# The first twelve products of the first MoE projection in plain fp32, and a copying transfer that waits for g alone

## The chip, the cores and the metric

The kernel runs on one core of a Trainium2 chip. The metric is the device time of one execution in microseconds, the median of several.

## The reference

```python
a2k = softmax(scale * agents @ k.T)          # 49 agents, 12480 keys
x   = softmax(scale * q @ agents.T) @ (a2k @ v)      # 12480 x 128
# first layer: w_in, w_out of 128 x 2048 and 2048 x 128
h = x @ w_in
P = a[0] + a[1] * h + a[2] * h**2 + a[3] * h**3
Q = 1.0 + abs(b[0]) * abs(h) + abs(b[1]) * h**2
g = P / (Q + 1e-06)
x = g @ w_out
# second layer, with its own weights
r = maximum(x @ w_in2, 0.0)
return (s * (r * r) + b2) @ w_out2
```

All inputs and the output are fp32.

## The kernel before

A lead-in of some 57 us turns keys, values and agents into the 49 x 128 product, which is folded into w_in. Then 26 tiles of 480 tokens follow, each in 8 slots; a slot handles two chunks of 128 hidden columns. Every engine walks the same slots in a software pipeline: in slot n TensorE makes the hidden values of slot n, the first projection of slot n - 4 (LAG_OUT1), the second layer's hidden values of slot n - 13 and its projection of slot n - 15, so the second layer starts in slot 13. VectorE and ScalarE turn the hidden values into g. The even chunk of the first projection is one product in plain fp32; the odd one is split into rounded parts: -g rounded (g_neg), the remainder g - round(g) (g_lo), and weights split likewise, in three products. g_lo is made by two transfers: SyncE's queue copies g, then GpSimd's queue adds g_neg onto it. In the first 12 slots GpSimd makes g_neg, later VectorE and ScalarE take turns; the tiles g_neg and g_lo have four buffers.

Of the kernel before, what the change touches and what calls it, by code (L numbers as in the profile page):

```python
# [25 lines left out]
ALU = mybir.AluOpType  # L26
ACT = mybir.ActivationFunctionType
AX_X = mybir.AxisListType.X
F32 = mybir.dt.float32
# [7 lines left out]
TILE = 480  # L37
# [37 lines left out]
COLSUM_SLOT = LAG_HID2 - 8  # L75
NEG_ALONE = 12
BODY = 2 * PAIRS
# [22 lines left out]
def build(nc, qT, kT, v, v_rest, agT, w_in1, w_out1, a, b, w_in2, w_out2, s2, b2, outT):  # L100
    ctx = ExitStack()
    with ctx:
# [115 lines left out]
        ln_ready, inv_ready, g_ready, out1_done = sem("ln_ready"), sem("inv_ready"), sem("g_ready"), sem("out1_done")  # L218
        gneg_ready, lo_begun = [sem("gneg_by_vector"), sem("gneg_by_scalar"), sem("gneg_by_pool")], sem("lo_begun")
        g_copied = [sem(f"g_copied{i}") for i in range(G_BUFS)]  # L220
# [39 lines left out]
        def ring_count(tile, j, lag):  # L260

            return tile(lag, 0) * (16 * PAIRS // G_BUFS) + 16 * ((j - lag) % PAIRS // G_BUFS + 1)

        def neg_made(tile, first, j, lag):

            n = first - lag
            if n < NEG_ALONE:
                return gneg_ready[2], n + 1
            done = tile(lag, 0) * (PAIRS // 2) + (j - lag) % PAIRS // 2 + 1
            if (j - lag) % 2 == 0:  # L270
                return gneg_ready[0], done - NEG_ALONE // 2
            return gneg_ready[1], done - NEG_ALONE // 2

        def neg_engine(first, j):
            return 2 if first - LAG_NEG < NEG_ALONE else (j - LAG_NEG) % 2

# [9 lines left out]
        def _(sp):  # L286
# [63 lines left out]
            def slot(at, at2, tile, first, j):  # L350
                n = first + R_BUFS - 1
                if R_BUFS <= n < Q_STEPS:
                    load_q(n)
                if runs(first, LAG_NEG):
                    gb = (j - LAG_NEG) % G_BUFS

                    sp.wait_ge(*neg_made(tile, first, j, LAG_NEG))
                    sp.dma_start(g_lo[:, gb, :].bitcast(F32), ubuf[:, (j - LAG_NEG) % U_BUFS, 1, :]).then_inc(g_copied[gb], 16)
                if runs(first, LAG_OUT2) and last_of_tile(j, LAG_OUT2):
                    store_y(tile(LAG_OUT2, 0), (j - LAG_OUT2) % BODY // PAIRS)  # L360
# [7 lines left out]
        def _(pe):  # L368
# [95 lines left out]
            def slot(at, at2, tile, first, j):  # L464
# [16 lines left out]
                if runs(first, LAG_OUT1):  # L481
                    po = (j - LAG_OUT1) % PAIRS
                    gb = (j - LAG_OUT1) % G_BUFS
                    pe.wait_ge(g_ready, at(1 - LAG_OUT1))
                    if first == LAG_OUT1:
                        pe.wait_ge(wout1_landed, 16)
                        pe.wait_ge(wout1_hi_ready, 1)
                        pe.wait_ge(wout1_neg_hi_ready, 1)
                        pe.wait_ge(wout1_neg_lo_ready, 1)
                        pe.wait_ge(aw_lo_ready, 4)  # L490
                    if po == 0 and first - LAG_OUT1 >= PAIRS:
                        pe.wait_ge(x1_hi_ready, tile(LAG_OUT1, 0))
                    x = acc1[:, 0:TILE]
                    nc.tensor.matmul(x, wout1_sb[:, 2 * po, :], ubuf[:, (j - LAG_OUT1) % U_BUFS, 0, :], start=(po == 0), stop=False)  # L494
                    pe.wait_ge(*neg_made(tile, first, j, LAG_OUT1))
                    nc.tensor.matmul(x, wout1_neg_hi[:, po, :], g_neg[:, gb, :], start=False, stop=False)  # L496
                    nc.tensor.matmul(x, wout1_neg_lo[:, po, :], g_neg[:, gb, :], start=False, stop=False)  # L497
                    pe.wait_ge(glo_ready[gb], ring_count(tile, j, LAG_OUT1))
                    nc.tensor.matmul(x, wout1_hi[:, po, :], g_lo[:, gb, :], start=False, stop=(po == PAIRS - 1)).then_inc(out1_done, 1)  # L499
                if first < LAG_HID2:  # L500
                    if first < 2:
                        pe.wait_ge(aw_lo_ready, first + 1)
                    if first < Q_STEPS:
                        q_step(first)
                if COLSUM_SLOT <= first < LAG_HID2:
# [57 lines left out]
        def _(act):  # L563
# [47 lines left out]
            nc.scalar.activation(av_sb[LO_ROW:STACK, :], acc1[LO_ROW:STACK, 0:D], ACT.Copy).then_inc(av_odd, 1)  # L611
            act.wait_ge(wout1_landed, 16)
            nc.scalar.activation(wout1_hi[:], wout1_odd, ACT.Copy).then_inc(wout1_hi_ready, 1)
            act.wait_ge(wout1_hi_ready, 1)
            nc.scalar.activation(wout1_neg_hi[:], wout1_hi[:].bitcast(F32), ACT.Copy, scale=-1.0).then_inc(wout1_neg_hi_ready, 1)
            for c in range(4):
# [7 lines left out]
            def slot(at, at2, tile, first, j):  # L624
# [19 lines left out]
                if p == Q_TURN_SLOT and next_tile:  # L644
                    q_take(tile(0, 2), 1 - parity)
                if runs(first, LAG_NEG) and neg_engine(first, j) == 1:
                    act.wait_ge(g_ready, at(1 - LAG_NEG))
                    if first >= LAG_NEG + G_BUFS:
                        act.wait_ge(out1_done, at(1 - LAG_NEG - G_BUFS))
                    nc.scalar.activation(g_neg[:, (j - LAG_NEG) % G_BUFS, :], ubuf[:, (j - LAG_NEG) % U_BUFS, 1, :], ACT.Copy,  # L650
                                         scale=-1.0).then_inc(gneg_ready[1], 1)
# [12 lines left out]
                if p == Q_EXP_SLOT and next_tile:  # L664
                    q_exp(tile(0, 2), tile(0, 1))
                if first < Q_STEPS:
                    q_copy(first)
                if first == 0:
                    act.wait_ge(win2_landed, 16)
                    nc.scalar.activation(win2_hi[:], w_in2_sb[:], ACT.Copy).then_inc(win2_hi_ready, 1)  # L670
                if runs(first, LAG_OUT2) and last_of_tile(j, LAG_OUT2):
                    par = (j - LAG_OUT2) % BODY // PAIRS
                    act.wait_ge(out2_done, at(1 - LAG_OUT2))
                    act.wait_ge(bias2_ready, 1)
                    act.wait_ge(y_stored[par], tile(LAG_OUT2, 0) * 8 + (16 if par == 0 else 8))
                    nc.scalar.activation(y_out[:, par, :], acc2[:, 0:TILE], ACT.Identity, scale=S2,
                                         bias=bias2[:, 0:1]).then_inc(y_out_ready, 1)
# [5 lines left out]
        def _(dve):  # L683
# [101 lines left out]
            def slot(at, at2, tile, first, j):  # L785
                p = j % PAIRS
                next_tile = first // PAIRS + 1 < TILES

                if runs(first, LAG_NEG) and neg_engine(first, j) == 0:
                    gb = (j - LAG_NEG) % G_BUFS  # L790
                    dve.wait_ge(g_ready, at(1 - LAG_NEG))
                    if first >= LAG_NEG + G_BUFS:
                        dve.wait_ge(out1_done, at(1 - LAG_NEG - G_BUFS))
                    nc.vector.tensor_scalar(g_neg[:, gb, :], ubuf[:, (j - LAG_NEG) % U_BUFS, 1, :], -1.0, None,
                                            ALU.mult).then_inc(gneg_ready[0], 1)
# [41 lines left out]
        def _(pool):  # L837
# [24 lines left out]
            q_rest(1)  # L862
            pool.wait_ge(wout1_hi_ready, 1)
            nc.gpsimd.tensor_tensor(wout1_neg_lo[:], wout1_hi[:].bitcast(F32), wout1_odd, ALU.subtract).then_inc(wout1_neg_lo_ready, 1)

            def slot(at, at2, tile, first, j):
                p = j % PAIRS
                next_tile = first // PAIRS + 1 < TILES
                if runs(first, LAG_SQ):
                    r = rbuf[:, (j - LAG_SQ) % R_BUFS]  # L870
                    pool.wait_ge(relu_ready, at(1 - LAG_SQ))
                    if first <= SLOTS:
                        if neg_engine(first, j) == 1:
                            pool.wait_ge(g_ready, at(-1))
                        else:
                            pool.wait_ge(*neg_made(tile, first, j, LAG_NEG))
                    nc.gpsimd.tensor_tensor(r, r, r, ALU.mult).then_inc(sq_ready, 1)  # L877
                if W2_SPLIT_SLOT <= first < W2_SPLIT_SLOT + 2:
# [4 lines left out]
                                            ALU.subtract).then_inc(win2_lo_ready, 1)  # L883
                if runs(first, LAG_NEG) and neg_engine(first, j) == 2:
                    gb = (j - LAG_NEG) % G_BUFS
                    pool.wait_ge(g_ready, at(1 - LAG_NEG))
                    if first >= LAG_NEG + G_BUFS:
                        pool.wait_ge(out1_done, at(1 - LAG_NEG - G_BUFS))
                    nc.gpsimd.tensor_scalar(g_neg[:, gb, :], ubuf[:, (j - LAG_NEG) % U_BUFS, 1, :], -1.0, None,  # L889
                                            ALU.mult).then_inc(gneg_ready[2], 1)  # L890
                if runs(first, LAG_NEG):
                    gb = (j - LAG_NEG) % G_BUFS
                    pool.wait_ge(g_copied[gb], ring_count(tile, j, LAG_NEG))
                    pool.sem_inc(lo_begun, 1)
                    nc.gpsimd.dma_start(g_lo[:, gb, :].bitcast(F32), g_neg[:, gb, :].bitcast(F32),  # L895
                                        accum_op=ALU.add).then_inc(glo_ready[gb], 16)
# [40 lines left out]
```

## Time and profile before

| | before |
|---|---|
| time, median of 3 (us) | 1213.0 |
| lowest to highest (us) | 1212.33 to 1213.03 |
| profiled execution, its own time (us) | 1215.61 |
| its span in the profile (us) | 1213.8 |
| TensorE matmul busy | 98% |
| VectorE busy | 88% |
| ScalarE busy | 89% |
| GpSimd busy | 55% |
| chain that ended last: TensorE | 85% |

The span is the time between the first and the last record of the core; the shares are of the span. "Busy" counts the time in which an engine executes an instruction. The chain that ended last is followed back from the last instruction, at each step to what released it. PE is TensorE, DVE VectorE, ACT ScalarE, POOL GpSimd, SP SyncE.

### The profile page before, as it was taken

To read this page: it belongs to the slowest core of one execution; us is meant where nothing else is said; L and a number is where in the kernel's file an instruction comes from. 1 tells how busy PE (TensorE), PEld (TensorE's weight loads), DVE (VectorE), ACT (ScalarE), POOL (GpSimd) and SP (SyncE) were. 2 spreads that over 40 slices of the span, in tenths; PEclk is the share of its full clock that TensorE was granted. 3 is DMA by queue.
4 is the path that set the end of the run, shared out by engine and by line. 5 is a ranking of instruction groups with operands and counts; after the bars stand their busy time and mean duration, and the time that the engine had idled before them with its cause. 6 is when DMAs were issued, how large, how long until landed. Compare 5 with 4: busy or idle time off the path is not lost.

```text
span 1213.8 us, 15707 instructions
## 1 busy us (share of the span) xinstructions
PE 1185.5 (98%) x4609; PEld 808.5 (67%) x4609; DVE 1071.3 (88%) x1131; ACT 1081.3 (89%) x1325; POOL 665.5 (55%) x521
## 2 busy tenths in 40 slices
PE   8879899999999999999999999999999999999998
PEld 2667666666666666666666666666666666666665
DVE  2699999999999999999999999999999999999940
ACT  4478899999999999999999999999999999999963
POOL 0154555556556556655655565565566556556565
PEclk9879999999999999999999999999999999999999
DMA  8945343434433443343343343334433434433430
GB/s 299 347 131 149 94 97 98 98 98 98 97 101 94 105 97 97 97 98 101 95 103 97 97 97 97 100 96 104 97 97 97 97 97 98 104 97 98 98 82 16
DMA packets 68805, 132.42 MB, mean 109 GB/s; under 512 B 7785, under 2 KB 64937, under 8 KB 66857
## 3 DMA queue, kind: packets, MB, share of 16 engines
q0 software_dynamic: 29952, 51.13, 23.7%
q1 hardware_dynamic: 38824, 80.95, 17.8%
q8 instruction: 14, 0.23, 0.1%
q14 instruction: 15, 0.11, 0.0%
HBM read 23.42 MB, written 6.39 MB: 25 GB/s over the span
## 4 chain that ended last, share of the span: by engine, by line
PE 85%; DVE 3%; DMA 3%; issue 3%; POOL 3%; ACT 3%; SPq 0%; ACTq 0%; DVEq 0%; POOLq 0%
PE acc L552 26%; PE acc L494 12%; PE hid L524 7%; PE hid L525 7%; PE hid L526 7%; PE hid L479 7%; PE hid L478 7%; PE acc L499 3%; PE acc L497 3%; PE acc L496 3%; DMA g_lo<-work 2%; POOL g_neg L889 1%; PE acc L412 1%; PE hid L388 1%; DVE work L831 1%
## 5 line engine op out<-in xcount | busy, mean ns | idle before, releaser
L877 POOL TENSOR_TENSOR work<-work 128x960 f32<-128x960 f32 x208 | 372.1, 1789 | 185.2 <-DVE work L831 93.3
L552 PE MATMUL acc<-work,wout_sb 128*128 128x480 f32 x832 | 368.3, 565 | 0.0
L895 POOL DMA_DIRECT2D g_lo<-g_neg x208 | 183.9, 884 | 288.2 <-DMA g_lo<-work 274.8
L801 DVE TENSOR_TENSOR work<-work,hid 128x960 f32<-128x960 f32 x208 | 238.9, 1149 | 36.7 <-ACT work L635 33.7
L813 DVE SCALAR_TENSOR_TENSOR work<-work,coef_den 128x960 f32<-128x960 f32 x208 | 269.1, 1294 | 0.0
L831 DVE SCALAR_TENSOR_TENSOR work<-work,coef 128x960 f32<-128x960 f32 x208 | 252.3, 1213 | 16.9 <-ACT work L663 16.9
L806 DVE SCALAR_TENSOR_TENSOR work<-work,coef,hid 128x960 f32<-128x960 f32 x208 | 252.4, 1214 | 6.5
L660 ACT ACTIVATE work<-hid 128x960 f32<-128x960 f32 x208 | 205.3, 987 | 42.9 <-PE hid L526 42.9
L478 PE MATMUL hid<-q_att,aw_hi 113*128 113x480 f32 x416 | 224.5, 540 | 3.7 <-DVE work L806 3.7
L552 PEld LDWEIGHTS acc<-work,wout_sb 128*128 128x128 f32 x832 | 157.0, 189 | 102.4 <-issue 89.0
L635 ACT ACTIVATE work<-hid,coef 128x960 f32<-128x960 f32 x208 | 225.2, 1083 | 0.0
L655 ACT ACTIVATE work<-work 128x960 f32<-128x960 f32 x208 | 212.3, 1021 | 3.8 <-DVE work L813 3.8
L663 ACT ACTIVATE work<-work 128x960 f32<-128x960 f32 x208 | 213.0, 1024 | 0.4
L631 ACT ACTIVATE work<-hid 128x960 f32<-128x960 f32 x208 | 204.9, 985 | 4.7 <-PE hid L479 4.1
L494 PE MATMUL acc<-work,wout_sb 128*128 128x480 f32 x416 | 202.9, 569 | 0.0
L524 PE MATMUL hid<-x_hi,win_hi 128*128 128x480 f32 x416 | 171.9, 413 | 0.1
L479 PE MATMUL hid<-q_att,aw_lo 113*128 113x480 f32 x416 | 159.3, 383 | 0.0
L525 PE MATMUL hid<-x_lo,win_hi 128*128 128x480 f32 x416 | 158.8, 382 | 0.0
L526 PE MATMUL hid<-x_hi,win_lo 128*128 128x480 f32 x416 | 158.3, 380 | 0.0
L496 PE MATMUL acc<-g_neg,wout_neg_hi 128*128 128x480 f32 x208 | 157.2, 756 | 0.0
L478 PEld LDWEIGHTS hid<-q_att,aw_hi 113*128 113x128 f32 x416 | 79.0, 190 | 47.3 <-issue 36.2
L479 PEld LDWEIGHTS hid<-q_att,aw_lo 113*128 113x128 f32 x416 | 79.5, 191 | 43.6 <-issue 36.1
(104 smaller groups left out, 1180.0 us busy)
## 6 DMA issues: line engine op xcount, KB each, us to landing
g_lo<-work SPq DMA_DIRECT2D x208, 240.0 KB, 2.2
g_lo<-g_neg POOLq DMA_DIRECT2D x208, 240.0 KB, 3.2
outT<-y_out SPq DMA_DIRECT2D x26, 240.0 KB, 2.0
work<-v SPq DMA_DIRECT2D x6, 1024.0 KB, 7.1
work<-qT SPq DMA_DIRECT2D x12, 480.0 KB, 3.9
work<-kT SPq DMA_DIRECT2D x5, 1024.0 KB, 5.3
w_in_sb<-w_in SPq DMA_DIRECT2D x2, 1024.0 KB, 11.9
wout_sb<-w_out SPq DMA_DIRECT2D x2, 1024.0 KB, 8.9
```

Source lines behind the costliest of these rows:

```text
L478: nc.tensor.matmul(h, aw_hi[:, cols], q_att[:, parity, :], start=True, stop=False)
L479: mm = nc.tensor.matmul(h, aw_lo[:, cols], q_att[:, parity, :], start=False, stop=True)
L494: nc.tensor.matmul(x, wout1_sb[:, 2 * po, :], ubuf[:, (j - LAG_OUT1) % U_BUFS, 0, :], start=(po == 0), stop=False)
L524: nc.tensor.matmul(h, win2_hi[:, cols], x_hi, start=True, stop=False)
L525: nc.tensor.matmul(h, win2_hi[:, cols], x_lo, start=False, stop=False)
L526: nc.tensor.matmul(h, win2_lo[:, cols], x_hi, start=False, stop=True).then_inc(h2_ready, 1)
L552: mm = nc.tensor.matmul(acc2[:, 0:TILE], wout2_sb[:, 2 * po + c, :], rbuf[:, (j - LAG_OUT2) % R_BUFS, c, :], start=(po == 0 and c == 0), s ...
L801: nc.vector.tensor_tensor(u, u, h, ALU.mult).then_inc(v_ready, 1)
L806: nc.vector.scalar_tensor_tensor(out=u, in0=u, scalar=A1, in1=h, op0=ALU.add, op1=ALU.mult).then_inc(w_ready, 1)
L813: nc.vector.scalar_tensor_tensor(out=q, in0=y, scalar=B_RATIO, in1=y, op0=ALU.add, op1=ALU.mult).then_inc(den1_ready, 1)
L831: nc.vector.scalar_tensor_tensor(out=u, in0=u, scalar=A0, in1=q, op0=ALU.add, op1=ALU.mult).then_inc(g_ready, 1)
L877: nc.gpsimd.tensor_tensor(r, r, r, ALU.mult).then_inc(sq_ready, 1)
```

## The change

In slots whose first projection belongs to the first twelve (PLAIN = 12), the odd chunk is one plain fp32 product, with no g_neg and no g_lo. From the thirteenth on the split form is used; GpSimd makes no g_neg any more. The copying transfer waits for g and, since it no longer waits for the g_neg that did so, for the product that last read its g_lo buffer. The split of w_out1 moves from before the slots into slots 3, 4 and 5. The loop steps_of yields the same steps as before. is_split is new and stands in the diff.

```diff
@@ -73,7 +73,8 @@
 LAG_SQ = LAG_HID2 + 1
 LAG_OUT2 = 15
 COLSUM_SLOT = LAG_HID2 - 8
-NEG_ALONE = 12
+PLAIN = 12
+W1_SPLIT_SLOT = 3
 BODY = 2 * PAIRS
 LEAD = 2 * BODY
 K_RING = 3
@@ -259,20 +260,21 @@
 
         def ring_count(tile, j, lag):
 
-            return tile(lag, 0) * (16 * PAIRS // G_BUFS) + 16 * ((j - lag) % PAIRS // G_BUFS + 1)
-
-        def neg_made(tile, first, j, lag):
-
-            n = first - lag
-            if n < NEG_ALONE:
-                return gneg_ready[2], n + 1
-            done = tile(lag, 0) * (PAIRS // 2) + (j - lag) % PAIRS // 2 + 1
-            if (j - lag) % 2 == 0:
-                return gneg_ready[0], done - NEG_ALONE // 2
-            return gneg_ready[1], done - NEG_ALONE // 2
-
-        def neg_engine(first, j):
-            return 2 if first - LAG_NEG < NEG_ALONE else (j - LAG_NEG) % 2
+            return tile(lag, 0) * (16 * PAIRS // G_BUFS) + (16 * ((j - lag) % PAIRS // G_BUFS + 1) - 16 * PLAIN // G_BUFS)
+
+        def neg_made(tile, j, lag):
+
+            done = tile(lag, 0) * (PAIRS // 2) + ((j - lag) % PAIRS // 2 + 1 - PLAIN // 2)
+            return gneg_ready[(j - lag) % 2], done
+
+        def is_split(first, lag):
+
+            return lag + PLAIN <= first < SLOTS + lag
+
+        def steps_of(first):
+            if first + 1 == min(LAG_HID2, Q_STEPS):
+                return range(first, Q_STEPS)
+            return range(first, first + 1) if first < min(LAG_HID2, Q_STEPS) else range(0)
 
         def runs(first, lag):
 
@@ -351,10 +353,14 @@
                 n = first + R_BUFS - 1
                 if R_BUFS <= n < Q_STEPS:
                     load_q(n)
-                if runs(first, LAG_NEG):
+                if is_split(first, LAG_NEG):
                     gb = (j - LAG_NEG) % G_BUFS
-
-                    sp.wait_ge(*neg_made(tile, first, j, LAG_NEG))
+                    product = counted(at(1 - LAG_NEG))
+                    if first >= LAG_NEG + PLAIN + G_BUFS:
+                        freed = counted(at(1 - LAG_NEG - G_BUFS))
+                        sp.wait_ge(out1_done, freed)
+                        sp.sem_inc(lo_free, 1)
+                    sp.wait_ge(g_ready, product)
                     sp.dma_start(g_lo[:, gb, :].bitcast(F32), ubuf[:, (j - LAG_NEG) % U_BUFS, 1, :]).then_inc(g_copied[gb], 16)
                 if runs(first, LAG_OUT2) and last_of_tile(j, LAG_OUT2):
                     store_y(tile(LAG_OUT2, 0), (j - LAG_OUT2) % BODY // PAIRS)
@@ -484,24 +490,30 @@
                     pe.wait_ge(g_ready, at(1 - LAG_OUT1))
                     if first == LAG_OUT1:
                         pe.wait_ge(wout1_landed, 16)
+                        pe.wait_ge(aw_lo_ready, 4)
+                    if first == LAG_OUT1 + PLAIN:
                         pe.wait_ge(wout1_hi_ready, 1)
                         pe.wait_ge(wout1_neg_hi_ready, 1)
                         pe.wait_ge(wout1_neg_lo_ready, 1)
-                        pe.wait_ge(aw_lo_ready, 4)
                     if po == 0 and first - LAG_OUT1 >= PAIRS:
                         pe.wait_ge(x1_hi_ready, tile(LAG_OUT1, 0))
-                    x = acc1[:, 0:TILE]
-                    nc.tensor.matmul(x, wout1_sb[:, 2 * po, :], ubuf[:, (j - LAG_OUT1) % U_BUFS, 0, :], start=(po == 0), stop=False)
-                    pe.wait_ge(*neg_made(tile, first, j, LAG_OUT1))
-                    nc.tensor.matmul(x, wout1_neg_hi[:, po, :], g_neg[:, gb, :], start=False, stop=False)
-                    nc.tensor.matmul(x, wout1_neg_lo[:, po, :], g_neg[:, gb, :], start=False, stop=False)
-                    pe.wait_ge(glo_ready[gb], ring_count(tile, j, LAG_OUT1))
-                    nc.tensor.matmul(x, wout1_hi[:, po, :], g_lo[:, gb, :], start=False, stop=(po == PAIRS - 1)).then_inc(out1_done, 1)
+                    x, u = acc1[:, 0:TILE], ubuf[:, (j - LAG_OUT1) % U_BUFS]
+                    nc.tensor.matmul(x, wout1_sb[:, 2 * po, :], u[:, 0, :], start=(po == 0), stop=False)
+                    if is_split(first, LAG_OUT1):
+                        pe.wait_ge(*neg_made(tile, j, LAG_OUT1))
+                        nc.tensor.matmul(x, wout1_neg_hi[:, po, :], g_neg[:, gb, :], start=False, stop=False)
+                        nc.tensor.matmul(x, wout1_neg_lo[:, po, :], g_neg[:, gb, :], start=False, stop=False)
+                        pe.wait_ge(glo_ready[gb], ring_count(tile, j, LAG_OUT1))
+                        nc.tensor.matmul(x, wout1_hi[:, po, :], g_lo[:, gb, :],
+                                         start=False, stop=(po == PAIRS - 1)).then_inc(out1_done, 1)
+                    else:
+                        nc.tensor.matmul(x, wout1_sb[:, 2 * po + 1, :], u[:, 1, :],
+                                         start=False, stop=(po == PAIRS - 1)).then_inc(out1_done, 1)
                 if first < LAG_HID2:
                     if first < 2:
                         pe.wait_ge(aw_lo_ready, first + 1)
-                    if first < Q_STEPS:
-                        q_step(first)
+                    for n in steps_of(first):
+                        q_step(n)
                 if COLSUM_SLOT <= first < LAG_HID2:
 
                     if first == COLSUM_SLOT:
@@ -609,10 +621,6 @@
             act.wait_ge(consts_ready, 5)
             act.wait_ge(v_used, VCHUNKS + 1)
             nc.scalar.activation(av_sb[LO_ROW:STACK, :], acc1[LO_ROW:STACK, 0:D], ACT.Copy).then_inc(av_odd, 1)
-            act.wait_ge(wout1_landed, 16)
-            nc.scalar.activation(wout1_hi[:], wout1_odd, ACT.Copy).then_inc(wout1_hi_ready, 1)
-            act.wait_ge(wout1_hi_ready, 1)
-            nc.scalar.activation(wout1_neg_hi[:], wout1_hi[:].bitcast(F32), ACT.Copy, scale=-1.0).then_inc(wout1_neg_hi_ready, 1)
             for c in range(4):
                 act.wait_ge(aw_ready, c + 1)
                 nc.scalar.activation(aw_hi[:, c * BANK:(c + 1) * BANK], aw_banks[c], ACT.Copy).then_inc(aw_hi_ready, 1)
@@ -643,9 +651,9 @@
                     nc.scalar.activation(x1_hi[:, par, :], acc1[:, 0:TILE], ACT.Copy).then_inc(x1_hi_ready, 1)
                 if p == Q_TURN_SLOT and next_tile:
                     q_take(tile(0, 2), 1 - parity)
-                if runs(first, LAG_NEG) and neg_engine(first, j) == 1:
+                if is_split(first, LAG_NEG) and (j - LAG_NEG) % 2 == 1:
                     act.wait_ge(g_ready, at(1 - LAG_NEG))
-                    if first >= LAG_NEG + G_BUFS:
+                    if first >= LAG_NEG + PLAIN + G_BUFS:
                         act.wait_ge(out1_done, at(1 - LAG_NEG - G_BUFS))
                     nc.scalar.activation(g_neg[:, (j - LAG_NEG) % G_BUFS, :], ubuf[:, (j - LAG_NEG) % U_BUFS, 1, :], ACT.Copy,
                                          scale=-1.0).then_inc(gneg_ready[1], 1)
@@ -663,11 +671,17 @@
                     nc.scalar.activation(q, q, ACT.Exp, scale=-1.0).then_inc(inv_ready, 1)
                 if p == Q_EXP_SLOT and next_tile:
                     q_exp(tile(0, 2), tile(0, 1))
-                if first < Q_STEPS:
-                    q_copy(first)
+                for n in steps_of(first):
+                    q_copy(n)
                 if first == 0:
                     act.wait_ge(win2_landed, 16)
                     nc.scalar.activation(win2_hi[:], w_in2_sb[:], ACT.Copy).then_inc(win2_hi_ready, 1)
+                if first == W1_SPLIT_SLOT:
+                    act.wait_ge(wout1_landed, 16)
+                    nc.scalar.activation(wout1_hi[:], wout1_odd, ACT.Copy).then_inc(wout1_hi_ready, 1)
+                if first == W1_SPLIT_SLOT + 2:
+                    act.wait_ge(wout1_hi_ready, 1)
+                    nc.scalar.activation(wout1_neg_hi[:], wout1_hi[:].bitcast(F32), ACT.Copy, scale=-1.0).then_inc(wout1_neg_hi_ready, 1)
                 if runs(first, LAG_OUT2) and last_of_tile(j, LAG_OUT2):
                     par = (j - LAG_OUT2) % BODY // PAIRS
                     act.wait_ge(out2_done, at(1 - LAG_OUT2))
@@ -786,10 +800,10 @@
                 p = j % PAIRS
                 next_tile = first // PAIRS + 1 < TILES
 
-                if runs(first, LAG_NEG) and neg_engine(first, j) == 0:
+                if is_split(first, LAG_NEG) and (j - LAG_NEG) % 2 == 0:
                     gb = (j - LAG_NEG) % G_BUFS
                     dve.wait_ge(g_ready, at(1 - LAG_NEG))
-                    if first >= LAG_NEG + G_BUFS:
+                    if first >= LAG_NEG + PLAIN + G_BUFS:
                         dve.wait_ge(out1_done, at(1 - LAG_NEG - G_BUFS))
                     nc.vector.tensor_scalar(g_neg[:, gb, :], ubuf[:, (j - LAG_NEG) % U_BUFS, 1, :], -1.0, None,
                                             ALU.mult).then_inc(gneg_ready[0], 1)
@@ -860,8 +874,6 @@
 
             q_divide(1)
             q_rest(1)
-            pool.wait_ge(wout1_hi_ready, 1)
-            nc.gpsimd.tensor_tensor(wout1_neg_lo[:], wout1_hi[:].bitcast(F32), wout1_odd, ALU.subtract).then_inc(wout1_neg_lo_ready, 1)
 
             def slot(at, at2, tile, first, j):
                 p = j % PAIRS
@@ -870,10 +882,10 @@
                     r = rbuf[:, (j - LAG_SQ) % R_BUFS]
                     pool.wait_ge(relu_ready, at(1 - LAG_SQ))
                     if first <= SLOTS:
-                        if neg_engine(first, j) == 1:
+                        if is_split(first, LAG_NEG) and (j - LAG_NEG) % 2 == 0:
+                            pool.wait_ge(*neg_made(tile, j, LAG_NEG))
+                        else:
                             pool.wait_ge(g_ready, at(-1))
-                        else:
-                            pool.wait_ge(*neg_made(tile, first, j, LAG_NEG))
                     nc.gpsimd.tensor_tensor(r, r, r, ALU.mult).then_inc(sq_ready, 1)
                 if W2_SPLIT_SLOT <= first < W2_SPLIT_SLOT + 2:
                     half = slice((first - W2_SPLIT_SLOT) * FF // 2, (first - W2_SPLIT_SLOT + 1) * FF // 2)
@@ -881,17 +893,16 @@
                     pool.wait_ge(u_ready, at(1))
                     nc.gpsimd.tensor_tensor(win2_lo[:, half], w_in2_sb[:, half], win2_hi[:, half].bitcast(F32),
                                             ALU.subtract).then_inc(win2_lo_ready, 1)
-                if runs(first, LAG_NEG) and neg_engine(first, j) == 2:
+                if first == W1_SPLIT_SLOT + 1:
+                    pool.wait_ge(wout1_hi_ready, 1)
+                    pool.wait_ge(u_ready, at(1))
+                    nc.gpsimd.tensor_tensor(wout1_neg_lo[:], wout1_hi[:].bitcast(F32), wout1_odd, ALU.subtract).then_inc(wout1_neg_lo_ready, 1)
+                if is_split(first, LAG_NEG):
                     gb = (j - LAG_NEG) % G_BUFS
-                    pool.wait_ge(g_ready, at(1 - LAG_NEG))
-                    if first >= LAG_NEG + G_BUFS:
-                        pool.wait_ge(out1_done, at(1 - LAG_NEG - G_BUFS))
-                    nc.gpsimd.tensor_scalar(g_neg[:, gb, :], ubuf[:, (j - LAG_NEG) % U_BUFS, 1, :], -1.0, None,
-                                            ALU.mult).then_inc(gneg_ready[2], 1)
-                if runs(first, LAG_NEG):
-                    gb = (j - LAG_NEG) % G_BUFS
+                    pool.wait_ge(*neg_made(tile, j, LAG_NEG))
+                    pool.sem_inc(lo_begun, 1)
                     pool.wait_ge(g_copied[gb], ring_count(tile, j, LAG_NEG))
-                    pool.sem_inc(lo_begun, 1)
+                    pool.sem_inc(lo_next, 1)
                     nc.gpsimd.dma_start(g_lo[:, gb, :].bitcast(F32), g_neg[:, gb, :].bitcast(F32),
                                         accum_op=ALU.add).then_inc(glo_ready[gb], 16)
                 if p == Q_SUM_SLOT and next_tile:
```

## Rows read from the trace of the kernel before

**Rows 1.** Chain that ended last, 90 to 260 us: start us, us, what.

```profile
113.16 1.48 POOL g_neg L889
...
118.36 1.49 POOL g_neg L889
...
132.66 0.77 PE acc L499
...
137.24 0.81 PE acc L494 x2
```

**Rows 2.** Waits from 66 to 134 us: in total, times, longest.

```profile
PE acc L499 <- DMA g_lo<-g_neg: 9.9, 7, 3.4
```

**Rows 3.** Windows: stretch, length, busy PE, PEld, DVE, ACT, POOL (instructions), clock, DMA share, GB/s.

```profile
140.00:182.00 42.00, 42.00 (x155) 28.64 (x154) 40.59 (x43) 39.60 (x49) 24.65 (x19) 1.00 0.40 97
```

**Rows 4.** Timeline of VectorE, 104 to 112 us: start us, us, what.

```profile
103.25 1.22 DVE L806 SCALAR_TENSOR_TENSOR work<-work,coef,hid 128x960 f32<-128x960 f32 x1
...
107.83 1.22 DVE L806 SCALAR_TENSOR_TENSOR work<-work,coef,hid 128x960 f32<-128x960 f32 x1
```

More of the change, by code:

```diff
@@ L218, in build @@
         ln_ready, inv_ready, g_ready, out1_done = sem("ln_ready"), sem("inv_ready"), sem("g_ready"), sem("out1_done")
-        gneg_ready, lo_begun = [sem("gneg_by_vector"), sem("gneg_by_scalar"), sem("gneg_by_pool")], sem("lo_begun")
+        gneg_ready, lo_begun, lo_free, lo_next = [sem("gneg_by_vector"), sem("gneg_by_scalar")], sem("lo_begun"), sem("lo_free"), sem("lo_next")
         g_copied = [sem(f"g_copied{i}") for i in range(G_BUFS)]
```

## Prediction

> Where the change acts, the kernel is bound by one chain of GpSimd and transfers. For each of the first twelve slots GpSimd writes the negated rounding (g_neg), a transfer copies g, and GpSimd issues the adding transfer before it starts on the next rounding: the two starts of g_neg are 5.20 us apart, and the chain runs this way until TensorE takes it over at 132.66 us [rows 1]. TensorE waits 9.9 us for the g_lo tiles in that stretch [rows 2]. From 140 us on TensorE is busy without a gap [rows 3], so what the lead-in saves stays saved to the end, and what the later part of the change (the copy no longer waits for the rounding) shortens lies off the path: I price it at zero.
>
> Removed: GpSimd's rounding and both transfers for twelve slots. The pace should then be VectorE's. Its four long operations repeat every 4.58 us when nothing holds them [rows 4]; with its small softmax operations I call it 4.75 us. The slots gain about 0.45 us each, some 5.5 us over twelve. The wait of TensorE before 132.66 us for the tenth product, which falls behind GpSimd's other work, is another 3 to 4 us. Added: the odd chunk in plain fp32 costs TensorE 0.81 us, as the even one does [rows 1], against three rounded products; only the three plain slots that already share TensorE with the second layer pay for that, about 0.6 us in all. The split of the weights, moved into slots 3 to 5, takes ScalarE and GpSimd a few us with slack to hold most of it; I take 1 us off. When the first split product comes, TensorE may wait again for its g_lo; the estimate takes that at about nothing more than before. Sum: 5.5 + 3.5 - 0.6 - 1 = 7.4 us, so 1205.5 us.
>
> The strongest way to the other side: in the steady part VectorE and ScalarE are busy 40.59 and 39.60 us of 42 [rows 3]; if the earlier copies move GpSimd's issues onto VectorE's operations and each of 196 slots loses 0.06 us, 12 us go and the time is 1217 us.
>
> I predict 1205.5 us, with a range of 1201 to 1210.5; faster 0.88, the same 0.06, slower 0.06.

## The result

The change makes the kernel faster by just under one per cent.

| | before | after |
|---|---|---|
| median (us) | 1212.66 | 1200.84 |
| lowest to highest (us) | 1212.17 to 1213.03 | 1200.28 to 1203.28 |
| ratio of after to before, 95% interval | | 0.9907 (0.9889 to 0.9924) |
| profiled execution: its time, its span (us) | 1215.61, 1213.8 | 1200.28, 1198.3 |

The forecast was 1205.5 us with a range from 1201 us; the median lies 0.2 us below that. The gain is 11.8 us where 7.5 us were forecast (measured against the 1212.66 us of this comparison; against the 1213.0 us known before, 12.2 us). The profiled executions differ by 15.3 us, as the one of before lies 2.9 us above its median. So the traces are compared below by the time from one slot to another, which leaves that apart.

The page of after, with the head of its chain (shares of the span):

```profile
span 1198.3 us, 16132 instructions
...
PE 1182.3 (99%) x4597; PEld 806.9 (67%) x4597; DVE 1061.0 (89%) x1131; ACT 1079.8 (90%) x1325; POOL 657.1 (55%) x497
...
PEclk9889999999999999999999999999999999999999
...
PE 93%; DVE 2%; ACT 2%; DMA 1%; issue 1%; ACTq 0%; SPq 0%; DVEq 0%
```

The chain is TensorE's for 93% (85% before); the transfers' share fell from 3% to 1%, and GpSimd, with 3% before, has left it.

What stands in the chain of before between the two roundings of [rows 1] (start us, us, what): the copy, GpSimd's wait until it has seen it, and the issue of the adding transfer.

```profile
114.66 2.23 DMA g_lo<-work
...
116.93 0.52 issue
...
117.46 0.90 POOL g_lo L895
```

The chain of waits of after from 66 to 140 us, to be held against it:

```profile
104.46 1.07 DVE work L815
...
109.03 1.06 DVE work L815
...
113.88 1.07 DVE work L815
...
118.62 1.07 DVE work L815
...
127.30 1.85 PE acc L564 x4
```

In before a rounding on GpSimd starts every 5.2 us from 92 to 118 us, and TensorE takes over only at 132.66 us. From 67 to 132 us no work of VectorE stands in that chain. In after the chain from 101 to 127 us is VectorE's work, one slot in 4.6 to 4.9 us (its L815 starts at 104.46, 109.03, 113.88 and 118.62 us), and TensorE takes over at 127.30 us. No g_lo transfer stands in it.

TensorE's longest waits from 66 to 134 us in after (in total, times, longest); [rows 2] had 9.9 us for g_lo in this place:

```profile
PE hid L536 <- ACT q_att L617: 1.8, 1, 1.8
...
PE hid L536 <- POOL x_lo L916: 1.0, 1, 1.0
...
PE hid L484 <- DVE work L820: 0.5, 1, 0.5
```

Windows of after (stretch, length, busy PE, PEld, DVE, ACT, POOL, granted clock, DMA share, GB/s):

```profile
66.00:87.00 21.00, 20.51 (x102) 15.64 (x102) 20.86 (x23) 19.43 (x25) 7.67 (x4) 0.81 0.34 93
...
80.00:103.00 23.00, 23.00 (x141) 18.12 (x142) 22.58 (x22) 21.80 (x28) 1.11 (x1) 1.00 0.28 76
...
140.00:182.00 42.00, 42.00 (x156) 28.65 (x154) 39.47 (x43) 39.90 (x50) 24.89 (x20) 1.00 0.41 101
```

The same stretch of before:

```profile
66.00:87.00 21.00, 15.49 (x68) 12.38 (x66) 19.60 (x22) 15.25 (x20) 11.30 (x9) 0.67 0.47 129
```

TensorE went from 15.49 to 20.51 us of work in these 21 us. From 80 to 103 us it has no gap in after, and VectorE, with 22.58 of 23 us, nearly none: the two are close to balance there. From 140 us on TensorE has no gap in either kernel, as in [rows 3]. A steady slot takes 5.26 us in both, so the gain is made in the first sixteen slots and then only carried to the end. The starts of TensorE's slots, read from the first product of each slot (us):

| from slot to slot | before | after | gain |
|---|---|---|---|
| 1 to 4 | 12.28 | 12.28 | 0.0 |
| 4 to 5 | 11.19 | 6.78 | 4.4 |
| 5 to 13 | 40.40 | 36.49 | 3.9 |
| 13 to 15 | 14.02 | 11.36 | 2.7 |
| 15 to 16 | 5.02 | 5.42 | -0.4 |
| 1 to 16 | 82.91 | 72.33 | 10.6 |

Behind slot 16 the two traces drift apart by another 1.1 us up to slot 207; 0.9 us of it falls between slots 32 and 40, and the other runs below show a like step of 0.8 to 0.9 us against this trace of before, so it belongs to that trace and not to the change. From slot 207 to the end before has 57.8 us and after 56.0 us; the other runs lie between.

### The profile page after: what moved, and what is told of

Its sections match the earlier page's. It is cut to its first block, busy times and chain, and to the rows that moved or that the text cites. A ratio compares the mean times of both kernels' runs of the same rounds, so it can differ in the third digit from the quotient of the medians.

```text
span 1198.3 us, 16132 instructions
## 1 busy us (share of the span) xinstructions
PE 1182.3 (99%) x4597; PEld 806.9 (67%) x4597; DVE 1061.0 (89%) x1131; ACT 1079.8 (90%) x1325; POOL 657.1 (55%) x497
## 4 chain that ended last, share of the span: by engine, by line
PE 93%; DVE 2%; ACT 2%; DMA 1%; issue 1%; ACTq 0%; SPq 0%; DVEq 0%
PE acc L564 28%; PE acc L501 13%; PE hid L537 8%; PE hid L538 7%; PE hid L536 7%; PE hid L484 7%; PE hid L485 7%; PE acc L507 4%; PE acc L505 4%; PE acc L504 4%; PE hid L394 1%; PE acc L418 1%; PE acc L438 1%; DVE work L815 1%; DVE work L827 1%
## 5 line engine op out<-in xcount | busy, mean ns | idle before, releaser
L845 DVE SCALAR_TENSOR_TENSOR work<-work,coef 128x960 f32<-128x960 f32 x208 | 252.6, 1214 | 18.8 <-ACT work L671 18.7
L815 DVE TENSOR_TENSOR work<-work,hid 128x960 f32<-128x960 f32 x208 | 239.1, 1149 | 33.9 <-ACT work L643 31.0
L827 DVE SCALAR_TENSOR_TENSOR work<-work,coef_den 128x960 f32<-128x960 f32 x208 | 260.7, 1253 | 0.0
L820 DVE SCALAR_TENSOR_TENSOR work<-work,coef,hid 128x960 f32<-128x960 f32 x208 | 252.5, 1214 | 6.5
L906 POOL DMA_DIRECT2D g_lo<-g_neg x196 | 172.0, 878 | 127.9 <-DMA g_lo<-work 93.3
L504 PE MATMUL acc<-g_neg,wout_neg_hi 128*128 128x480 f32 x196 | 147.5, 752 | 0.0
```

The source lines that it names most:

```text
L815: nc.vector.tensor_tensor(u, u, h, ALU.mult).then_inc(v_ready, 1)
L820: nc.vector.scalar_tensor_tensor(out=u, in0=u, scalar=A1, in1=h, op0=ALU.add, op1=ALU.mult).then_inc(w_ready, 1)
L827: nc.vector.scalar_tensor_tensor(out=q, in0=y, scalar=B_RATIO, in1=y, op0=ALU.add, op1=ALU.mult).then_inc(den1_ready, 1)
L845: nc.vector.scalar_tensor_tensor(out=u, in0=u, scalar=A0, in1=q, op0=ALU.add, op1=ALU.mult).then_inc(g_ready, 1)
```

## The experiments

The theory going in: the lead slots of before lose their time to one order of work, in which GpSimd rounds, the copy waits for that rounding, GpSimd waits for the copy to issue the adding transfer, and only then rounds the next chunk. Rivals: the long fourth slot with its low TensorE clock; GpSimd's roundings slowing VectorE; and, for the later part of the change and for the moved split, a share of their own.

### The early copy alone

```diff
 # the kernel before, SyncE, in all slots
-sp.wait_ge(*neg_made(tile, first, j, LAG_NEG))
+if first >= LAG_NEG + G_BUFS:
+    sp.wait_ge(out1_done, freed)      # the product that last read this g_lo buffer
+    ...
+sp.wait_ge(g_ready, product)
 sp.dma_start(g_lo[...], ubuf[...])
 # GpSimd, before it issues the adding transfer (the sem_inc lines are left out)
+pool.wait_ge(*neg_made(tile, first, j, LAG_NEG))
 pool.wait_ge(g_copied[gb], ...)
```

> The kernel before with one part of the change alone: in all slots the copying transfer waits for g (and for its buffer), not for the rounding. The first twelve odd chunks stay split, GpSimd still rounds them, and all transfers stay. Theory 1 (the lost time of the lead slots is the order rounding, copy, issue of the adding transfer, one behind the other on GpSimd, 5.2 us a slot): the copy leaves that order, GpSimd needs 1.5 + 0.9 us a slot, VectorE's 4.6 us set the pace, and the kernel takes 1202 to 1205 us. Theory 2 (the price is the long fourth slot, in which TensorE stands still for the first g_lo and its clock falls): that wait gets only 1.5 us shorter, and the time is 1209 to 1212 us. Theory 3 (GpSimd's roundings slow VectorE's operations beside them): they stay, and the time is 1209 us or more.

Measured: 1204.88 us, ratio 0.9929 (0.9909 to 0.995). 7.8 us of the 11.8 us come from this one edit, with every chunk still split and GpSimd still rounding. Its chain of waits from 64 to 140 us (start us, us, what):

```profile
70.88 1.40 POOL g_neg L894
72.41 0.58 issue
72.99 3.60 DMA g_lo<-g_neg
77.13 1.66 PE hid L378 x16
...
108.99 1.08 DVE work L806
...
113.56 1.06 DVE work L806
...
118.41 1.08 DVE work L806
```

The adding transfer of the first chunk goes out at 72.99 us, 2.1 us after the rounding began; in before it takes 4.3 us, as the copy of 2.3 us still stands between them. From 106 us on the chain is VectorE's work (slots 4.6 and 4.9 us apart), and no rounding on GpSimd stands in the chain behind the first. So the time is theory 1's. Theory 2 was right about the wait, which went from 3.35 us to 1.82 us, but not about what hangs on it: the fourth slot became 3.7 us shorter, out of the 8.5 us that this trace gains from slot 1 to 16. It is a large share of the loss, and it hangs on the same order of work. Theory 3 is not told apart by this time alone, as VectorE's lengthened steps are gone here as well (its denominator step takes 1214 ns on average from 78 to 126 us, 1533 ns in before); against it speaks the chain of before, in which VectorE has no part from 67 to 132 us.

### The roundings off GpSimd

```diff
-NEG_ALONE = 12
+NEG_ALONE = 0      # VectorE and ScalarE take turns from the first slot on
```

> The kernel before, but VectorE and ScalarE take turns at the rounding from the first slot on; GpSimd makes none. All products stay split and the copy still waits for the rounding. Theory 1: the copy no longer stands behind GpSimd's rounding and issue, so the order is broken too; VectorE gets half a rounding a slot, 0.2 us, and the time is 1203 to 1206 us. Theory 2: the fourth slot still waits for two transfers, 1208 to 1212 us. Theory 3: the roundings that slow VectorE are gone, 1203 to 1206 us, as in theory 1; the run with the early copy alone tells the two apart.

Measured: 1210.38 us, ratio 0.9972 (0.996 to 0.9984). That is 2.3 us, and the 1203 to 1206 us of theories 1 and 3 missed. The time lies in theory 2's range, but not for its reason: slot 4 took 6.4 us here, against 11.2 us in before. From slot 4 to 12 the trace gains 6.6 us, which theories 1 and 3 both allow; it loses 2.5 us ahead of slot 4 and 1.9 us behind slot 12, which neither had priced. So this run shows what the moved roundings cost and does not part the two theories. VectorE's timeline (start us, us, what) and its groups from 78 to 126 us (busy us, mean ns) show both sides:

```profile
69.35 2.44 DVE L794 TENSOR_SCALAR g_neg<-work 128x480 fp32r<-128x480 f32 x1
```

```profile
L813 DVE SCALAR_TENSOR_TENSOR work<-work,coef_den 128x960 f32<-128x960 f32 x10 | 12.1, 1214 | 0.0
```

VectorE's denominator step L813 is back at 1214 ns, where it took 1533 ns in the same stretch of before (seven of the nine at 1.21 us, two at 2.28 and 3.03 us). But the first rounding on VectorE takes 2.44 us beside GpSimd's split of the second layer's weights, and slot 4 starts 2.5 us later after slot 1 than in before. From slot 12 to 16 it needs 25.2 us against 23.3 us.

### The copy waits again, behind the plain slots

```diff
 # the kernel after, SyncE
-if first >= LAG_NEG + PLAIN + G_BUFS:
-    sp.wait_ge(out1_done, freed)
-    ...
-sp.wait_ge(g_ready, product)
+sp.wait_ge(*neg_made(tile, j, LAG_NEG))
```

> The kernel after, with one part undone: from the thirteenth slot on the copying transfer waits for the rounding again. My theory: that wait lies off the path once TensorE is busy without a gap, so 1200.8 us, within 0.7 us. Rival: the later part of the change brought some of the gain, by the first split products in slots 16 to 18 or by smaller gaps later (the two traces differ by 1.2 us between slots 32 and 120), and the time is 1202.5 us or more.

Measured: 1201.79 us, ratio 0.9902 (0.9881 to 0.9924), between its two expectations; the interval covers that of after (0.9889 to 0.9924). From slot 1 to slot 24 its trace loses 0.2 us against that of after, and from 24 to 200 another 0.1 us. Once the twelve plain slots are there, the early copy is worth 1.0 us by the medians and 0.3 us by the traces, within the intervals: no gain is shown for it. It spares a wait that GpSimd, not TensorE, has: GpSimd waits 240.9 us for the copy from 140 to 1170 us in before, and TensorE is busy all the while.

### The split of the weights ahead of the slots again

```diff
 # the kernel after, ScalarE ahead of the slots (and GpSimd's part likewise)
+act.wait_ge(wout1_landed, 16)
+nc.scalar.activation(wout1_hi[:], wout1_odd, ACT.Copy)...
+...
+nc.scalar.activation(wout1_neg_hi[:], wout1_hi[:].bitcast(F32), ACT.Copy, scale=-1.0)...
 # and the same lines out of slots 3, 4 and 5
```

> The kernel after, with one part undone: the split of the output weights of the first layer stands before the slots again, on ScalarE and GpSimd. Theory A (the slots start 2.0 us earlier in the trace of after because this work left the way): 1202.5 to 1203 us. Theory B (that start differs from run to run with the transfers and TensorE's clock, and the split had stood in a gap): 1200.3 to 1201.3 us.

Measured: 1201.22 us, ratio 0.9897 (0.9877 to 0.9916). Theory B: where the split stands changes nothing that can be measured. The first slot of all these traces starts between 52.2 and 56.6 us, and with the lead-in of after unchanged it started at 53.41 us in one kernel and at 54.97 us in another, so the 2.0 us by which after starts sooner than before are within the spread of the lead-in.

### Four plain chunks, and none

```diff
 # the kernel after
-PLAIN = 12
+PLAIN = 4
 # and, in the other run, the split of the weights ahead of the slots and
+PLAIN = 0
```

> The kernel after with one size changed: the first four odd chunks in plain fp32 instead of the first twelve, so eight more are split, rounded by VectorE and ScalarE, with the copy that waits for g alone. In question is where the 4 us come from that the early copy alone (1204.9 us) leaves to the full change (1200.8 us). Theory A (they lie in the first slots of the first projection, where TensorE waits for the first g_lo at a falling clock): four plain chunks bring them all, and the time is 1200.5 to 1202 us. Theory B (they come slot by slot, from waits for g_lo and from the roundings in all twelve slots): it takes 1203 to 1205 us.

> The kernel after with one part undone: no odd chunk is in plain fp32 (the split of the weights stands ahead of the slots for that). What stays is the early copy, and roundings by VectorE and ScalarE from the first slot on; GpSimd makes none. If the wait of the copy for the rounding is what kept the kernel with the roundings off GpSimd at 1210.4 us, this one is at 1203 to 1206 us, near the 1204.9 us of the early copy with GpSimd's roundings. If it is instead the rounding itself that VectorE takes on (0.4 us a second slot, and 2.4 us for the first one beside GpSimd's weight split), the time is 1208 us or more.

Measured: four plain chunks 1203.96 us, ratio 0.9918 (0.9887 to 0.9948); none 1207.97 us, ratio 0.995 (0.9936 to 0.9964), against a before of 1213.64 us in this comparison. The intervals of four and of after overlap; by the medians theory B came nearer for the first, and the second lies at the edge of its second reading. It is 3.1 us above the early copy with GpSimd's roundings (1204.9 us, ratio 0.9929, from the other comparison): by the ratios, and by the traces below, it costs time to put the rounding on VectorE and ScalarE. The slot starts of all runs say where (us from slot to slot):

| kernel | 1 to 12 | 12 to 16 | median |
|---|---|---|---|
| before | 59.6 | 23.3 | 1212.7 |
| roundings off GpSimd | 55.4 | 25.2 | 1210.4 |
| none plain, early copy | 54.9 | 24.8 | 1208.0 |
| early copy alone, GpSimd rounds | 53.9 | 20.5 | 1204.9 |
| four plain | 51.9 | 25.0 | 1204.0 |
| twelve plain, the copy waits again | 51.1 | 20.9 | 1201.8 |
| twelve plain, split of the weights ahead | 51.1 | 20.7 | 1201.2 |
| after: twelve plain | 51.8 | 20.6 | 1200.8 |

Neither theory had it: up to slot 12, four plain chunks bring nearly as much as twelve, 0.8 us less than in two of the three kernels with twelve (in the third, after, slot 4 took 6.8 us in its trace and 6.1 us in the two others). Most of what the other eight bring is in slots 12 to 16, where the second layer joins. Wherever VectorE and ScalarE round there, these slots take 24.8 to 25.2 us; with the early copy and GpSimd's roundings, or with none, they take 20.5 to 20.9 us. What the early copy alone leaves to the full change lies elsewhere: slots 4 and 5 take 13.6 us with it and 11.4 us in after, 2.2 us, as much as the two traces differ by from slot 1 to 16 (2.1 us). TensorE's timeline with four plain chunks (start us, us, what, [idle before <- releaser]) and the window over it:

```profile
121.51 0.67 PE L394 MATMUL hid<-ident,q_split 120*113 120x120 f32 x4 [1.32 <-ACT work L668]
...
124.67 0.48 PE L536 MATMUL hid<-x_hi,win_hi 128*128 128x480 f32 x1 [1.83 <-ACT q_att L617]
```

```profile
106.94:131.93 24.99, 20.80 (x77) 14.12 (x76) 24.25 (x28) 22.86 (x30) 11.84 (x10) 0.86 0.41 99
```

The same stretch of slots in after, with its longest wait:

```profile
122.43 0.49 PE L536 MATMUL hid<-x_hi,win_hi 128*128 128x480 f32 x1 [1.76 <-ACT q_att L617]
```

```profile
108.06:128.61 20.55, 17.65 (x73) 11.55 (x72) 20.41 (x24) 18.09 (x23) 7.03 (x6) 1.00 0.08 21
```

The wait of 1.8 us for ScalarE's q_att stands in both, so it is not what parts them. With four plain chunks TensorE stands still for 4.2 us of its 25.0 us, with twelve for 2.9 us of 20.6 us; the larger part is its busy time, 20.80 us against 17.65 us, at a granted clock of 0.86 against 1.00. What starts it, VectorE's added roundings, ScalarE's, or ScalarE's wait for the g it rounds (1.53 us ahead of the one at 119.10 us), was not taken apart.

## Why the prediction was right in direction and short in size

A slot is one turn of the pipeline, with two chunks of 128 hidden columns; slot 4 is the first with a product of the first projection, and from slot 13 on the second layer shares TensorE.

**What bounds the lead slots: right, and it is the main cause.** The prediction said that before lost its time to one order of work: GpSimd rounds, the copy waits for that rounding, GpSimd waits for the copy, issues the adding transfer and only then rounds the next chunk. That is shown: with the copy freed from the rounding in the kernel before, and nothing else changed, the kernel took 1204.9 us against 1212.7 us, 7.8 us of the 11.8 us of the full change. In before a rounding started on GpSimd every 5.2 us from 92 to 118 us, and in the chain that ended last no work of VectorE stood from 67 to 132 us. The full change reaches its time by having neither rounding nor transfer in those slots.

**The size of the pace: right per slot, but not over twelve.** The prediction expected VectorE to set slots of 4.75 us, and a gain of 0.45 us a slot, 5.5 us over twelve. In after VectorE's last long operation repeats every 4.73 us on average from 79.43 to 121.98 us, and VectorE makes up the chain from 101 to 127 us. Slots 5 to 13 took 40.4 us before and 36.5 us after, 0.49 us a slot, which over these eight slots makes 3.9 us; 1.2 us of that is slot 5 alone, which before still starts at TensorE's lower clock.

**The late tenth product: right, a little smaller.** Forecast were 3 to 4 us for TensorE's wait that ended at 132.66 us. That wait was 2.90 us; slots 13 to 15 became 2.7 us shorter, with a new wait of 1.8 us for ScalarE in its place.

**The step that failed: the fourth slot had no term of its own.** The prediction spread one pace over twelve slots, 0.45 us for each. But slot 4 took 11.2 us before and 6.8 us after, 4.4 us, the largest single piece. The prediction itself quoted TensorE's seven waits for g_lo, 9.9 us in total and 3.4 us the longest; that longest one is the wait of slot 4, and with the 2.90 us of the tenth product it makes 6.3 of the 9.9 us. The timeline of TensorE in before (start us, us, what) shows the slot:

```profile
72.36 1.80 PE L494 MATMUL acc<-work,wout_sb 128*128 128x480 f32 x2
...
78.14 0.77 PE L499 MATMUL acc<-g_lo,wout_hi 128*128 128x480 f32 x1 [3.35 <-DMA g_lo<-g_neg]
78.71 3.28 PE L373 MATMUL hid<-ag_pad,work 128*120 128x49 f32 x16
```

and in after:

```profile
70.33 1.80 PE L501 MATMUL acc<-work,wout_sb 128*128 128x480 f32 x2
71.93 1.81 PE L510 MATMUL acc<-work,wout_sb 128*128 128x480 f32 x2
73.53 1.99 PE L379 MATMUL hid<-ag_pad,work 128*120 128x49 f32 x16
75.34 0.47 PE L484 MATMUL hid<-q_att,aw_hi 113*128 113x480 f32 x1
```

Windows of before around it (stretch, length, busy PE, PEld, DVE, ACT, POOL, granted clock, DMA share, GB/s):

```profile
67.65:74.45 6.80, 4.65 (x13) 3.12 (x12) 6.76 (x8) 6.05 (x10) 4.19 (x2) 0.50 0.22 57
74.50:77.85 3.35, 0.29 (x2) 0.00 (x0) 3.35 (x5) 2.15 (x3) 2.53 (x2) 1.00 0.66 174
77.90:84.70 6.80, 6.56 (x24) 5.69 (x24) 6.53 (x6) 3.04 (x5) 2.84 (x3) 0.50 0.63 177
```

Both enter the slot at the lower of TensorE's two levels, 1.2 GHz (the same two plain products take 1.80 us here and 0.97 us later on, at 2.4 GHz), after waits for VectorE. In before TensorE then stands still for 3.35 us for the first g_lo. Its clock is back at the upper level while it stands still, and behind the wait it is at the lower level again until 84.7 us: the sixteen small score products take 3.28 us. In after it works through, is at the upper level from 74 us on, and the same sixteen take 1.99 us. From 66 to 87 us the granted clock was 0.67 in before and 0.81 in after. The Trainium skill, page "TensorE: Matmul & The Clock Gate", section "What's actually happening", knows just two such states, 1.2 and 2.4 GHz, the lower one for an idle engine; the durations here agree. So the slot lost more than the wait of 3.35 us: 4.4 us. With nothing but the copy freed from the rounding the wait was 1.82 us, and this slot had already lost 3.7 us of its length.

**The price of the plain products: sized at 0.6 us for three slots, and not seen there.** The prediction charged only the slots that TensorE shares with the second layer. Slot 15 took 5.42 us in after against 5.02 us in before, but with the copy freed and every chunk still split it took 5.41 us too, so these 0.4 us are not the plain product's. It is paid elsewhere: where TensorE has no gap, a lead slot took 4.61 us with the plain product and 4.46 us with the split one (slots 7 to 9 of the kernel with the copy freed). That is 0.15 us each, 0.81 us against three rounded products of 0.22 us. As VectorE needs 4.73 us a slot there, it should cost little in the end; no run shows how much.

**The moved split of the weights: priced at 1 us, measured at nothing.** Put back ahead of the slots, the kernel took 1201.2 us against 1200.8 us. This term, too, was mis-sized.

**The later part of the change: priced at zero, and it held within what can be told.** With the copy waiting for the rounding again behind the plain slots, the kernel took 1201.8 us, and the intervals overlap. The strongest way to a slower kernel, the earlier copies pushing GpSimd's issues onto VectorE in the steady part, did not come: a steady slot takes 5.26 us in both.

**The sum.** The forecast terms make 7.4 us (1205.6 us; 1205.5 us was written), the traces 10.6 us from slot 1 to 16. Slot 4 brought 4.0 us more than its share of the pace, and the moved split cost 1 us less; the other terms together came out nearly 2 us smaller, so their errors partly made up for the missing one.

**What was not asked: whether twelve is the number.** With the first four chunks plain the kernel took 1204.0 us, with none 1208.0 us. Up to slot 12 four do nearly as well as twelve (51.9 us from slot 1, against 51.8 us in after and 51.1 us in two other kernels with twelve); the other eight save the roundings of VectorE and ScalarE in slots 12 to 16, 25.0 us against 20.6 us, where the second layer starts.

Of the 11.8 us, 10.6 us are seen in slots 1 to 16 of the two traces. The rest is within what differs from trace to trace: the first slot starts between 52.2 and 56.6 us, and the stretch behind slot 207 takes 56.0 to 57.8 us.

## What to carry to other kernels

When a stage that prepares operands goes round in one engine's order (make a part, wait for its transfer, issue the next transfer, make the next part), look first for the wait that ties the transfer to the part: freeing the copy here gave two thirds of what leaving the whole work out gave. Price the first turn of a pipeline by itself: here its wait was the longest of seven, and it was paid again in the tensor engine's clock. A list of waits with the longest one beside the total says when a mean per turn will mislead. Work moved from a half-idle engine to the engine that sets the pace can undo the gain: with the copy freed and no plain chunk, the kernel took 1204.9 us (ratio to before 0.9929) with the roundings on half-idle GpSimd and 1208.0 us (0.995) with them on VectorE and ScalarE.

## What the runs showed of the hardware

A VectorE operation can take much longer beside a GpSimd one; it depends on both operations and on which of them begins first. VectorE's denominator step, whose two inputs both lie in SBUF, in the timeline of before (start us, us, what):

```profile
70.45 1.57 DVE L813 SCALAR_TENSOR_TENSOR work<-work,coef_den 128x960 f32<-128x960 f32 x1
...
75.59 1.87 DVE L813 SCALAR_TENSOR_TENSOR work<-work,coef_den 128x960 f32<-128x960 f32 x1
...
88.04 1.21 DVE L813 SCALAR_TENSOR_TENSOR work<-work,coef_den 128x960 f32<-128x960 f32 x1
...
104.39 1.21 DVE L813 SCALAR_TENSOR_TENSOR work<-work,coef_den 128x960 f32<-128x960 f32 x1
```

and GpSimd's roundings beside the second and the third:

```profile
75.56 1.73 POOL L889 TENSOR_SCALAR g_neg<-work 128x480 fp32r<-128x480 f32 x1
...
87.02 1.69 POOL L889 TENSOR_SCALAR g_neg<-work 128x480 fp32r<-128x480 f32 x1
```

With no GpSimd work beside it, at 104.39 us, the step takes 1.21 us. Where it begins 0.03 us behind a rounding (at 70.42 and 75.56 us) it takes 1.57 and 1.87 us. Where it begins 1.0 us into one, at 88.04 us, it takes 1.21 us as if alone, and the rounding takes 1.69 us, where one without such a step beside it took 1.40 us (with the copy freed, at 93.64 us). The Trainium skill, page "SBUF — State Buffer", section "Who interferes with whom", says that a VectorE instruction with two SBUF inputs contends with a GpSimd instruction that reads SBUF; the trace agrees, as one of the two or both take longer, and with the early copy a step that takes one input from PSUM took 1.19 us beside such a rounding. With the roundings taken off GpSimd, the first one on VectorE took 2.44 us beside GpSimd's split of the weights, and ended at 71.79 us, just behind that split (71.52 us); it took 0.41 us at 123.23 us in after.

This was not the main cause. With the copy freed GpSimd rounds as before, beside other steps of VectorE (at 73.80 and 78.90 us), and the denominator step is at 1214 ns on average from 78 to 126 us, so that run alone does not part the two. But VectorE's work has no part in the chain of before from 67 to 132 us, and with the roundings off GpSimd and the copy still waiting the step was at 1214 ns as well, while the kernel took 1210.4 us.
